# Gated scan and two expert layers on one core: first-layer gathers two blocks ahead, weights split by quarters, unread products around the list

**Profile.** One profiled execution on the slowest core, in us unless ns is written; L12 is line 12 of the kernel. 1 busy time (PEld: TensorE's weight loads), 2 busy tenths in 40 slices (PEclk: granted clock), 3 DMA queues, 4 the chain that ended last, 5 costly groups with the idle time before them and its releaser, 6 DMA issues. The chain is left out here.

```text
span 1543.5 us, 28631 instructions
## 1 busy us (share of the span) xinstructions
PE 1237.1 (80%) x9270; PEld 1171.8 (76%) x9271; DVE 866.3 (56%) x2307; ACT 701.6 (45%) x1218; POOL 472.3 (31%) x581
## 2 busy tenths in 40 slices
PE   4666551115789989898989899939999999999997
PEld 3565541002689989898979899938999999999997
DVE  6777778886546465555555556544534443434432
ACT  5555535451345454555555546523434443433332
POOL 2444430000424243433333333323323332322322
PEclk8877875555799999999999999969999999999999
DMA  6666630000312121202121211143213221311111
GB/s 205 211 191 194 190 115 27 0 1 1 100 51 73 51 88 37 92 34 88 37 85 37 86 41 34 35 139 101 94 47 95 96 95 48 100 41 39 49 44 41
DMA packets 73774, 120.84 MB, mean 78 GB/s; under 512 B 7830, under 2 KB 56607, under 8 KB 73728
## 3 DMA queue, kind: packets, MB, share of 16 engines
q1 hardware_dynamic: 55168, 66.76, 13.6%
q0 software_dynamic: 18560, 53.54, 10.9%
HBM read 87.01 MB, written 35.10 MB: 79 GB/s over the span
## 5 line engine op out<-in xcount | busy, mean ns | idle before, releaser
L874 PE MATMUL ps<-xTh,w1h 128*128 128x256 f32 x1312 | 376.0, 287 | 1.7 <-ACT xTh L644 1.7
L875 PE MATMUL ps<-xTh,w1l 128*128 128x256 f32 x1312 | 372.4, 284 | 0.0
L878 PE MATMUL ps<-xTl,w1h 128*128 128x256 f32 x1312 | 372.3, 284 | 0.0
L1496 DVE SCALAR_TENSOR_TENSOR hidl<-ps,hidh 128x512 fp32r<-128x512 f32 x328 | 223.9, 691 | 263.1 <-ACT hidh L649 263.1
L649 ACT ACTIVATE hidh<-ps 128x512 fp32r<-128x512 f32 x328 | 195.3, 595 | 249.5 <-PE ps L878 249.2
L874 PEld LDWEIGHTS ps<-xTh,w1h 128*128 128x128 f32 x1312 | 252.4, 192 | 2.5 <-ACT xTh L644 2.5
L875 PEld LDWEIGHTS ps<-xTh,w1l 128*128 128x128 f32 x1312 | 252.6, 193 | 1.8
L878 PEld LDWEIGHTS ps<-xTl,w1h 128*128 128x128 f32 x1312 | 252.5, 192 | 0.2 <-DVE xTl L1424 0.2
L928 PE MATMUL ps<-w2hl,hidh 128*128 128x512 f32 x672 | 240.3, 402 | 0.0
L496 POOL DMA_INDIRECT y_rows<-yrow,place x86 | 96.3, 1120 | 347.6 <-issue 285.4
L893 PE MATMUL ps<-w2hl,hidh 128*128 128x256 f32 x640 | 191.9, 300 | 0.0
(11 more groups left out here) (268 smaller groups left out, 2152.1 us busy)
## 6 DMA issues: line engine op xcount, KB each, us to landing
w1st<-in_moe_w_dram SPq DMA_DIRECT2D x16, 1024.0 KB, 5.1
w2st<-in_moe_w_dram SPq DMA_DIRECT2D x16, 1024.0 KB, 5.9
xrow<-y_rows POOLq DMA_DIRECT2D x44, 258.0 KB, 3.1
arena<-in_r_gate_dram SPq DMA_DIRECT2D x19, 512.0 KB, 4.4
arena<-in_i_gate_dram SPq DMA_DIRECT2D x19, 512.0 KB, 5.5
arena<-in_x_dram SPq DMA_DIRECT2D x19, 512.0 KB, 6.2
h_rows<-w2st POOLq DMA_DIRECT2D x19, 512.0 KB, 3.8
y_rows<-arena SPq DMA_DIRECT2D x8, 258.0 KB, 3.4
```

Of the source, the lines that this page charges most:

```text
L874: pe.matmul(o, wh, xTh[:, hf, :], start=(hf == 0), stop=False)
L875: pe.matmul(o, wl, xTh[:, hf, :], start=False, stop=False)
L878: mm = pe.matmul(o, wh, xTl[:, hf, :], start=False, stop=(hf == HB - 1))
L1496: dve.scalar_tensor_tensor(out=hidl[:, 2 * fp:2 * fp + 2, :].rearrange("p c t -> p (c t)"), in0=bank(fp), scalar=0.0, in1=hidh[:, 2 * fp:2 ...
```

**Old kernel.**

| | before |
|---|---|
| time, median of 3 | 1542.05 us |
| profiled execution: time, span | 1545.07 us, 1543.5 us |
| TensorE products busy | 1237.1 us (80%) |
| VectorE, ScalarE, GpSimd busy | 866.3, 701.6, 472.3 us |
| mean granted TensorE clock | 0.883 |

**Computes.**

```python
# 1. gated scan over the sequence: h = a_t * h + sqrt(1 - a_t^2) * sigmoid(i) * x
x = attn_out.reshape(B * S, D)
# 2. first expert layer: capacity N // E = 1264 tokens for each expert
logits = x @ w_gate
order = np.argsort(-logits.flatten())
for idx in order:
    tok, e = (int(idx) // E, int(idx) % E)
    if assigned[tok] >= 0 or counts[e] >= cap: continue
    assigned[tok] = e; counts[e] += 1
out[mask] = np.maximum(x[mask] @ w1[e], 0.0) @ w2[e]          # for each expert
# 3. second expert layer: argmax of cosine logits, gated by the softmax weight
xn = x / (np.linalg.norm(x, axis=-1, keepdims=True) + 1e-06)
logits = xn @ en.T / tau
out[mask] = gate_w[mask, None] * (np.maximum(x[mask] @ w1[e], 0.0) @ w2[e])
```

**Change tried.** The first layer's gathers go to two buffers of their own in the arena, two blocks ahead, each buffer with its semaphore. The weights are split in four pieces, one in each of an expert's first four blocks. The first layer's five blocks are written out instead of looped. TensorE gets 26 products of 512 columns before the list and 40 behind it, whose results nobody reads.

```diff
-        gi = sb("gi", [P, SUB], I32)
+        gi = sb("gi", [P, 2, SUB], I32)
...
+        xr = [arena[:, rows_at + k * SUB * D:rows_at + (k + 1) * SUB * D].rearrange("p (s d) -> p s d", s=SUB)
+              for k in range(2)]
...
-        def blocks1(eng, e, par, first, rest):
-            g0, p0 = e * NB1, par * NB1 % 2
-            first(g0, p0)
-            pairs = (NB1 - 1) // 2
-            if pairs:
-                with eng.Fori(0, pairs) as i:
-                    rest(g0 + 2 * i + 1, 1 - p0)
-                    rest(g0 + 2 * i + 2, p0)
...
+        def blocks1(eng, e, par, one):
+            for b in range(NB1):
+                one(e * NB1 + b, (par * NB1 + b) % 2, b)
...
                 if not (isinstance(ge, int) and ge == 0):
-                    sp.wait_ge(wl_done, 2 * ge - 1)
+                    sp.wait_ge(wl_done, PIECES * ge - PIECES // 2)
...
-                    sp.wait_ge(wl_done, 2 * ge)
+                    sp.wait_ge(wl_done, PIECES * ge)
...
-            def gather(g):
-                if not (isinstance(g, int) and g == 0):
-                    pool.wait_ge(xT_ready[0], g)
+            def gather(g, par):
+                if not (isinstance(g, int) and g < 2):
+                    pool.wait_ge(xT_ready[0], g - 1)
...
-                        xrow[:, s, 0:D], None, h_rows,
-                        bass.IndirectOffsetOnAxis(ap=gi[:, s:s + 1], axis=0)).then_inc(gathered[0], 16)
+                        xr[par][:, s, :], None, h_rows,
+                        bass.IndirectOffsetOnAxis(ap=gi[:, par, s:s + 1], axis=0)).then_inc(row_gathered[par], 16)
...
-            gather(0)
+            gather(0, 0)
+            gather(1, 1)
...
-                def one(g, par_g):
-                    gather(g + 1)
+                def one(g, par_g, b):
+                    gather(g + 2, par_g)
                     take_rows(g, par_g)
                     send(g, par_g)
...
+            def high_part(ge, par, k):
+                if k == 0:
+                    act.wait_ge(w1_loaded, 16 * (ge + 1))
+                if k == 2:
+                    act.wait_ge(w2_loaded, 16 * (ge + 1))
+                if k < 2:
+                    act.activation(w1h[:, par, k, :], w1st[:, k, :], ACT.Copy).then_inc(wh_done, 1)
+                else:
+                    c = slice((k - 2) * FC // 2, (k - 1) * FC // 2)
+                    act.activation(w2h[:, par, c, 0:D], w2st[:, c, :], ACT.Copy).then_inc(wh_done, 1)
...
+                def one(g, par_g, b):
                     hidden(0, g)
                     x_high(0, g + 1)
                     exps(g)
                     norms(g)
-                    high_parts(e + 1, 1 - par)
+                    if b < PIECES:
+                        high_part(e + 1, 1 - par, b)
                     y1(g)
...
+            def keep_busy(products):
+                for _ in range(products):
+                    pe.matmul(bank(4), onesb[:, :], amask_f[:, 0:512], start=True, stop=True)
+
+            keep_busy(26)
             for c, (t0, n) in enumerate(PICKS):
                 pe.wait_ge(pick_in, 2 * (c + 1))
...
+            keep_busy(40)
             pe.wait_ge(table_made, 1)
-            turn_x(0, 0)
+            turn_x(0, 0, xr[0], 0)
...
-                def first(g, par_g):
-                    start(g, par_g)
-                    low_w1(e + 1, 1 - par)
-                    choose(g)
-                    low_w2(e + 1, 1 - par)
+                def one(g, par_g, b):
...
                     choose(g)
+                    if b < PIECES:
+                        low_part(e + 1, 1 - par, b)
```

More of the change, by code:

```diff
@@ L82, in gated_scan_two_moes @@
     BY_ACT = 240
+    PIECES = 4
+    assert NB1 >= PIECES
     EXACT_COUNTS = HI_BITS + LO_BITS + ID_BITS + 3
@@ L153, in gated_scan_two_moes @@
         ss = sb("ss", [P, T1 + SUB], F32)
-        gi = sb("gi", [P, SUB], I32)
+        gi = sb("gi", [P, 2, SUB], I32)
         oi = sb("oi", [P, SUB], I32)
-        row1 = sb("row1", [P, T1 + SUB], I32)
+        row1 = sb("row1", [P, T1 + 2 * SUB], I32)
         orig1 = sb("orig1", [P, T1 + 2 * SUB], F32)
@@ L234, in gated_scan_two_moes @@
         spent = carve(E)
-        assert taken[0] <= arena.shape[1] - P * PICK // 2
+        assert taken[0] <= arena.shape[1] - P * PICK // 2 - 2 * SUB * D
         taken[0] = W // 2
@@ L256, in gated_scan_two_moes @@
         g_at, g_expert, g_first, last_g = carve(G2), carve(G2), carve(G2), carve(1)
+        after_slots = arena.shape[1] - P * PICK // 2
         slots = arena[:, arena.shape[1] - P * PICK // 2:].bitcast(BF16).rearrange("p (r t) -> p r t", t=PICK)
-        assert taken[0] <= arena.shape[1] - P * PICK // 2
+        assert taken[0] <= arena.shape[1] - P * PICK // 2 - 2 * SUB * D
+        rows_at = after_slots - 2 * SUB * D
+        xr = [arena[:, rows_at + k * SUB * D:rows_at + (k + 1) * SUB * D].rearrange("p (s d) -> p s d", s=SUB)
+              for k in range(2)]
         consts_dma, tri_made, iota_made = sem("consts_dma"), sem("tri_made"), sem("iota_made")
@@ L294, in gated_scan_two_moes @@
                       "y_ready", "y_out"))
+        row_gathered = [sem("row_gathered0"), sem("row_gathered1")]
         idx_copied, y_high = sem("idx_copied"), sem("y_high")
@@ L351, in experts, with blocks @@
             expert(E - 1, 1)
[L353 to L367, removed]
-        PICKS = [(t, min(PICK, NT - t)) for t in range(0, NT, PICK)]
-        def blocks1(eng, e, par, first, rest):
-            g0, p0 = e * NB1, par * NB1 % 2
-            first(g0, p0)
-            pairs = (NB1 - 1) // 2
-            if pairs:
-                with eng.Fori(0, pairs) as i:
-                    rest(g0 + 2 * i + 1, 1 - p0)
-                    rest(g0 + 2 * i + 2, p0)
-            if (NB1 - 1) % 2:
-                rest(g0 + NB1 - 1, (p0 + NB1 - 1) % 2)
+        def blocks(eng, e, first, rest):
+            g0 = eng.value_load(plan[0:1, 0, ds(e, 1)], min_val=0, max_val=BL2 - 1)
+            end = eng.value_load(plan[0:1, 1, ds(e, 1)], min_val=1, max_val=BL2)
+            first(g0)
+            with eng.If(end > g0 + 1):
+                with eng.Fori(g0 + 1, end) as g:
+                    rest(g)
+        PICKS = [(t, min(PICK, NT - t)) for t in range(0, NT, PICK)]
+        def blocks1(eng, e, par, one):
+            for b in range(NB1):
+                one(e * NB1 + b, (par * NB1 + b) % 2, b)
         @block.sync
@@ L479, in _ @@
                 pool.wait_ge(rows_stored[j], 16 * sum(len(loads(t)) > j for t in tiles_of))
-            def gather(g):
-                if not (isinstance(g, int) and g == 0):
-                    pool.wait_ge(xT_ready[0], g)
+            def gather(g, par):
+                if not (isinstance(g, int) and g < 2):
+                    pool.wait_ge(xT_ready[0], g - 1)
                 for s in range(SUB):
-                    pool.tensor_copy(gi[:, s:s + 1], row1[:, ds(g * SUB + s, 1)]).then_inc(idx_copied, 1)
+                    pool.tensor_copy(gi[:, par, s:s + 1], row1[:, ds(g * SUB + s, 1)]).then_inc(idx_copied, 1)
                 for s in range(SUB):
@@ L515, in expert1 @@
             def expert1(e, par):
-                def one(g, par_g):
-                    gather(g + 1)
+                def one(g, par_g, b):
+                    gather(g + 2, par_g)
                     take_rows(g, par_g)
                     send(g, par_g)
-                blocks1(pool, e, par, one, one)
+                blocks1(pool, e, par, one)
             experts(pool, 0, expert1)
@@ L572, in one @@
                     scatter(g)
-                blocks(pool, 1, e, one, one)
+                blocks(pool, e, one, one)
             experts(pool, 1, expert2)
             total = pool.value_load(plan[0:1, 1, E - 1:E], min_val=1, max_val=BL2)
+            for k in range(2):
+                pool.wait_ge(row_gathered[k], 16 * SUB * (BL1 + 2) // 2)
             pool.wait_ge(scattered, total * 32 + 32)
@@ L650, in hidden @@
                                    ACT.Relu).then_inc(hh_done[m], 1)
-            high_parts(0, 0)
+            for k in range(PIECES):
+                high_part(0, 0, k)
             for c in range(len(PICKS)):
@@ L679, in expert1 @@
             def expert1(e, par):
-                def rest(g):
+                def one(g, par_g, b):
                     hidden(0, g)
@@ L684, in rest @@
                     norms(g)
+                    if b < PIECES:
+                        high_part(e + 1, 1 - par, b)
                     y1(g)
[L687 to L691, removed]
-                    high_parts(e + 1, 1 - par)
-                    y1(g)
-                blocks(act, 0, e, first, rest)
+                blocks1(act, e, par, one)
             experts(act, 0, expert1)
@@ L722, in first @@
                     if not (isinstance(e, int) and e == E - 1):
-                        high_parts(E + e + 1, 1 - par)
+                        for k in range(PIECES):
+                            high_part(E + e + 1, 1 - par, k)
                     y2(g)
```

(65 more changed lines are left out.)

**Outcome.** Change in run time: -3.9%.

The kernel after takes 1483.43 us (median of 4 runs, 1482.77 to 1485.17), the kernel before 1543.3 us (median of 4, 1541.8 to 1545.17). The ratio is 0.9613, 95% interval 0.9597 to 0.963: 59.9 us faster. The profiled spans are 1543.5 and 1481.2 us, 62.3 us apart.

The account below looks back on a forecast made before the run. TensorE was taken to bound the first layer's forty blocks, held up by transposes waiting for gathered rows. Waits 39.3, slow clock 20, list 5 and first block 3, some 67 us saved, gave 1475 us, range 1462 to 1491.

Parts of the forecast that it names:

- this wait: First layer's forty blocks: TensorE's transposes wait for gathered rows, 39.3 us in 9 waits; the earlier gather removes all of it.
- The slow clock behind each wait: First layer, after each stall: TensorE runs at a low granted clock; about 2.5 us times 8, 20 us saved.
- Why the rows were late: First layer: the stall comes with a DMA burst moving the next expert's weights and next block's rows together, 236 GB/s.
- Quartering the weights: First layer: removes no work, only shortens each hold-up of the other engines, which are not the limit; no saving counted.
- The list: 79 TensorE products taking 23 us at clock 0.50 behind 8.8 us of idleness; 26 unread products ahead save 5 us.
- the limit that the prediction named: In the list: if it starts at full clock, VectorE's supply limits it, saving 10 us at best.
- the halfway guess between 0 and 10 us: In the list: 10 us saved at best, but the clock may not hold, so 5 us was taken.
- The first block: First layer's first block, 55 products in 10 us at clock 0.65: gains about 3 us.
- The 40 products behind the list: Between the list and the first transposes: the 40 further unread products hide in the 9.9 us there.
- The sum: Whole kernel: 39.3 + 20 + 5 + 3, some 67 us saved.
- The strongest way to slower: Unrolled blocks stop TensorE 2 us each fetching code, unread products overrun 10 us, gather gain halves: about 1560 us; slower 0.03.
- the gather's 59 us: First layer: the forecast gain from earlier gathers, 39.3 us of waits plus 20 us of slow clock.

**Why the prediction was right, and where its terms were off.**

**The main cause.** The kernel gained 60 us because the gathered rows of the first layer no longer come late. With the gathers two blocks ahead as the only change (TensorE's blocks looped in pairs to fit it), the kernel before went from 1541.04 to 1485.79 us and its first layer (from its first transposes to the second layer's) from 625.9 to 568.8 us; all 39.3 us of waits for rows, in 9 places, were gone. That is 55 of the 60 us. The prediction named this wait, took all of it, and was right.

**The slow clock behind each wait** was put at 20 us, 2.5 us for each of eight waits. The first layer got 57.1 us shorter by the look-ahead alone; less the 39.3 us of waits that leaves 17.8 us. The mechanism held: in the kernel before the granted clock fell to 0.50 during a wait of 4.9 us (499.9 to 504.9 us) and stayed there until 509.4 us, so that 505 to 510 us had 27 products; in the kernel after it had 45, at 1.00. There were seven such slow stretches and not eight, at the waits of 4.8 us and more; the two short waits (1.8 and 0.8 us) had none. They reached 31.5 us past the ends of the waits. With a product each 0.21 us in them instead of 0.12 us, that makes some 14 us of the 17.8 (an estimate from these rows); the rest was not traced.

**Why the rows were late** was told only by half. The prediction saw the weights and the rows on the DMA engines at once. With the weight loads of experts 1 to 7 cut to an eighth, 20.7 us of waits were still there: 1.9 us instead of 4.9 us for most experts, and 4.85 us at the one place with a whole load. The other half is VectorE: its subtraction over 2048 columns holds up GpSimd, whose gather instruction takes 2.66 us instead of 1.0, and when the subtraction ends, the load of w2 starts with the gather's last rows. Either delay could cost a wait only because the gather stands in GpSimd's program behind a scatter that waits for VectorE, some 7 us longer than its buffer asked for; no run here moved it ahead. The Trainium skill ("SBUF — State Buffer", section "Who interferes with whom") says that a VectorE instruction with two SBUF inputs and a GpSimd instruction that reads SBUF exclude each other. The trace agrees: index copies of 0.34 us took 1.21 us beside a subtraction of 1.23 us. The same section infers that such a VectorE instruction does not hold up the making of DMA descriptors; for these indirect gathers, which read their indices from SBUF, the runs show that the instruction as a whole is held up (2.64 us with small weight loads).

**Quartering the weights** had no term: it "removes no work" and shortens hold-ups of engines "which are not the limit". The first is true, the second was wrong as a reason. Spreading the pieces is indeed worth nothing: with all pieces back in one block the kernel after took 1483.88 us. Their shorter length is worth something even with the look-ahead: without the unread products the kernel after took 1495.63 us, and 1500.39 us with long operations in one block. The long ones delay VectorE's choice of experts, for which TensorE then waits 0.4 to 0.5 us in eight places. Without the look-ahead their length is worth far more: cutting each long operation in two, in the kernel before and with nothing else, gave 39.5 us (1501.51 us), because GpSimd gets in between the halves and its rows go out ahead of the weights. The two cures are not additive: 55 us by the look-ahead alone, 40 us by the halves alone, 60 us by the whole change. And spreading the pieces is harmful without the look-ahead: with gathers one block ahead, 1526.88 us spread against 1502.12 us in one block, since a piece then stood beside the gather in four blocks of five, with waits of up to 2.4 us in a schedule with no slack.

**The list** was put at 5 us and gave nothing: 22.98 us for its 79 products against 22.99 us. The 26 products ahead of it did raise the clock (1.00 from 361.0 to 367.6 us), but the fifth list product started 1.17 us after the first in both kernels, although in the kernel before all of them ran at 0.50; so for the few products that ran at 1.00 their pace was no better. And the clock fell back to 0.50 1.2 us into the list, behind 1.5 us of idleness ahead of it and while the list itself ran without a gap. Nor was VectorE's supply the limit that the prediction named: VectorE had written the last operands at 381.6 us, 7.8 us before the list ended. What sets its pace no run tested; both operands of its products are read with a stride, those of the unread ones are not. The step that failed was the halfway guess between 0 and 10 us: the pace of the list was taken to follow the clock with no row that showed it.

**The first block** was put at 3 us and gave 2.3 us: with the unread products cut to 8 columns the first layer took 567.3 us, with the full ones 565.0 us. The 40 products behind the list did hide ahead of the first transposes, as forecast: these came 0.4 us after them.

**The written-out blocks** had no term in the sum. They cost 3.2 us in the kernel after, two stops of 1.6 us where TensorE jumps back to the head of its loop of ten blocks; looped in pairs, as in the kernel before with the look-ahead, it has none, though it then jumps back over a body of six blocks. Without the unread products the same stops were 5.1 and 4.6 us, with a granted clock of 0.50 around their ends (540.8 to 547.6 and 684.2 to 687.6 us), and the kernel took 1495.63 us; with the products made 8 columns wide but left in place it took 1485.88 us. That their place in the program counts is shown; which property of it is not. The Trainium skill ("Runtime: NRT & Kernel Launch", section "Instruction fetch mechanics") says that a taken branch to code outside the two pages at hand waits for a DMA of that page. The stops at the jump back fit that; why they have two lengths, no page says and no run here shows. Its remark that kernels for this reason prefer full unrolling is not tested here: ten blocks written out inside a loop still jump back, and the shorter bodies are the ones without stops.

**The sum** was 67 us against 62.3 us between the profiled spans. From the look-ahead alone (57.1) to the whole (60.8) it is 2.3 us for the first block, about 4.3 us for waits on VectorE's choice of experts that the shorter weight operations took away (8.4 us in 10 places with the look-ahead alone, of which the 4.1 us at the layer's end stay), less 3.2 us lost at the jumps: 3.4 of 3.7 us. The remaining 1.5 us lie outside the first layer, and no run ties them to the change. So of the 67 us forecast, the list (5 us), the slow clock (2) and the first block (1) gave less; the shorter operations (4) and the jumps (3 lost) had no term, and that they nearly cancel is luck.

The strongest way to slower, 2 us of stop in each block and an overrun of 10 us of the unread products, did not come: a stop comes once in ten blocks, and the products did not overrun. Its 1560 us does not follow from its own terms either: 2 us in each of forty blocks and 10 us, less half of the gather's 59 us, makes some 1600 us.

**What to carry to other kernels.**

When an engine waits for a transfer, first look whether the schedule leaves that transfer any slack in the blocks without a wait, and what stands ahead of it on the engine that issues it. Here it had none (issued whole at 470.3, used at 472.1), and then any small hold-up, a long operation on another engine or a load on the same queues, becomes a wait. One more block of look-ahead cures all such causes at once; cutting the long operation in two cures most of it at no cost in memory. When parts of a change are priced, put each alone into the kernel before as well as taking it out of the kernel after: here the second way said that shorter operations are worth 5 us and the first that they are worth 40 us. And undo exactly one property: putting the pieces back into one block said nothing of their length.

**What the runs showed of the hardware that I had not expected.**

- A subtraction of two SBUF operands on VectorE (2.29 us) stretches a GpSimd indirect gather that starts under it from 1.0 to 2.6 or 2.7 us, and one of 1.23 us stretches two tiny index copies from 0.34 to 1.21 us.
- A gather of 256 rows lands 1.9 us after its issue, and 4.8 us after it when 1 MB of weights starts with it.
- TensorE, busy to 100% with the list at 0.29 us a product, stays at 1.2 GHz for all of its 23 us in the kernel before; in the kernel after it starts the list at 2.4 GHz, behind 1.5 us of idleness, and is back at 1.2 GHz 1.2 us into the list.
- The jump back of a loop of ten written-out blocks stops TensorE for 1.4 to 1.8 us in the five runs with 66 products in front of the loop, 512 or 8 columns wide, and for 4.6 to 5.1 us in the two without them.
